# A decayed linear-attention and two-layer expert kernel: states handed on every 64 tokens instead of 128, updates in quarters of the array, last layer by channels

## The chip, the cores and the metric

One core of one Trainium2 chip runs the whole program. The metric is device time in microseconds for one execution. TensorE is PE in the profile, VectorE is DVE, ScalarE is ACT, GpSimd is POOL, and SyncE, which only issues transfers here, is SP.

## The reference, cut to what matters

Two sequences of 768 tokens, 8 heads of 48 channels. A state of 48 x 48 per head decays by a weight per channel at every token:

```python
for t in range(S):
    cur = einsum('bhd,bhe->bhde', u * k[t], v[t])
    y[t] = einsum('bhd,bhde->bhe', r[t], state + cur)
    state = w * state + einsum('bhd,bhe->bhde', k[t], v[t])
x = y as 1536 tokens of 384 channels
for e in range(4):                       # E = 4 experts, FE = 1024
    out += p[:, e] * (relu(x @ w1[e]) @ w2[e])
h = out @ w_in                           # 384 to 2048
return elu(h) @ w_out                    # 2048 to 384
```

## The kernel before, in words

**Attention.** A unit is 256 tokens of two heads (`TW`, `NU` = 24 units): six tiles of 256 tokens, four pairs of heads in each; three tiles ("thirds" below) make one sequence. A unit has two chunks of 128 tokens (`CH`). Within a chunk the effect of earlier tokens on later ones is made by levels of blocks of 4, 8, 16, 32, 64 and 128 tokens (`LV`, L29): at each level the keys of the first half of a block meet the queries of its second half. VectorE scales keys and queries by powers of the decay (`keys`, `queries`, L483 to L500), TensorE makes the scores (L806, one matmul per level and head, two heads in two halves of the array, rows and columns 0 and 64), VectorE masks them (L510, L516), and TensorE multiplies them with the values (`output`, L829, L839). Tokens' own and direct predecessors' terms come through `local` (L820). What lies before the chunk comes through a state: `update` (L794, L802) multiplies scaled keys with values for both heads at once, contraction 128, output 112 x 96 (the off-diagonal blocks are not used), one matmul per chunk, none for the last chunk of a sequence; VectorE's `state` (L519, L526, L529) decays and adds; `output` reads the state with one matmul of 128 columns per head and chunk (L849), none for the first chunk of a sequence.

**Evacuation.** The result is split into a high part (ScalarE, L684) and a low part (VectorE, L538). Every product of the dense layers is made of three fp32r matmuls, high with high, high with low, low with high (`three`, L788, lines L790 to L792).

**First expert beside attention.** From unit 4 on (`LAG`), each unit carries two steps of the first expert's first layer (`first_step`, 9 matmuls of 256 columns) and two of its second (`second_step`, 9). The order on TensorE is written out by hand in the loop at L896: second step, first step, update, second step, first step, local, output, scores of the next unit. From unit 24 to 28 only the steps are left. At a tile's end VectorE multiplies the sums with the gates (`sums`, L560, L567 and L570), after the low parts (`low_step`, L554, L556) and keys of that unit; the next tile's first `second_step` waits for it.

**Experts 1 to 3 and the last two layers** go in tiles of 512 tokens. A step of the first layer is 9 matmuls of 512 columns (weights stationary). A step of the second layer is, for experts, three outputs by channels with 512 columns; for the last layer it is token-major: four outputs of 128 tokens, moving 384 columns, 12 matmuls (L929). ScalarE's exponential of each step is L715, its relu L711. VectorE adds the four parts (L662 to L668), SP stores them (L384).

**Order of transfers.** SP issues all transfers in program order (L323 to L389): per unit `load_rk` (two), `load_nat` (two: rows, and the predecessors' shifted copy of 64 rows), `load_vl` (one), and six moves of the last pair's channels per tile (`move_tail`). GpSimd makes the scaled keys for the states, the queries' products and the values (L402 to L447), and later the low part of weights (L396).

Two waits that matter here, the update's and local's:

```python
pe.wait_ge(ks_done, u + 1)                    # update, L796
pe.wait_ge(st_done, states_to(2 * u - 1))
pe.wait_ge(xlo_done, u)
pe.wait_ge(vq_done, u + 1)                    # local, L824
pe.wait_ge(st_done, states_to(2 * u + 1))
```

## Time and profile before

| | |
|---|---|
| three runs | 725.43, 725.68, 726.09 us, median 725.68 |
| profiled execution | 724.71 us, its span 722.9 us |
| PE busy | 707.0 us, 98% (5777 matmul instructions) |
| PE's weight loads | 625.1 us, 86% |
| DVE, ACT, POOL busy | 341.1, 174.5, 200.0 us |

A matmul's length in the profile includes its way through the array, so neighbours overlap. An fp32 matmul shows as two instructions. `arena` is the shared buffer of attention's tiles. "x48" merges neighbours of one group in the timeline; the length is then from the first's start to the last's end.

### The profile page before, as it was taken

What the parts mean: (1) busy time and instruction counts of PE and PEld (TensorE: products, weight loads), DVE (VectorE), ACT (ScalarE), POOL (GpSimd) and SP (SyncE); (2) the same over time, 40 slices, a digit from 0 to 9 for tenths busy, and PEclk for the clock granted to TensorE, in tenths of its full rate; (3) what the DMA queues carried; (4) which work ended last, traced back from release to release, by engine and by line L of the source; (5) the groups of instructions that cost most, each with busy time, mean ns of one, the idle gap of its engine ahead of it and who ended that gap; (6) DMA issues with size and microseconds to landing.
All of it is one profiled execution on the core that took longest, in us unless ns stands there. A gap on an engine that the chain in (4) does not pass through costs nothing.

```text
span 722.9 us, 14694 instructions
## 1 busy us (share of the span) xinstructions
PE 707.0 (98%) x5777; PEld 625.1 (86%) x5777; DVE 341.1 (47%) x803; ACT 174.5 (24%) x305; POOL 200.0 (28%) x252
## 2 busy tenths in 40 slices
PE   7799999999989999999999999999999999999997
PEld 4699999999988888888888888888789999898987
DVE  7867776667422132332413142432465455645444
ACT  1231111111124110231111321213342324422231
POOL 7897654555316000260000430003500004400000
PEclk9999999999999999999999999999999999999999
DMA  8846544434145000030000220001400001001001
GB/s 232 238 136 213 172 136 118 131 111 130 29 138 169 1 0 0 24 129 20 0 0 0 87 87 0 0 0 42 132 1 0 0 0 65 23 0 44 11 32 44
DMA packets 26446, 48.73 MB, mean 67 GB/s; under 512 B 3824, under 2 KB 13856, under 8 KB 26272
## 3 DMA queue, kind: packets, MB, share of 16 engines
q1 hardware_dynamic: 26400, 48.10, 21.8%
q8 instruction: 31, 0.51, 0.3%
q14 instruction: 15, 0.12, 0.1%
HBM read 44.53 MB, written 2.38 MB: 65 GB/s over the span
## 4 chain that ended last, share of the span: by engine, by line
PE 95%; DVE 2%; issue 1%; DMA 1%; SPq 0%; ACT 0%; DVEq 0%
PE psW L790 10%; PE psW L792 9%; PE psW L791 9%; PE psH L790 8%; PE psH L792 8%; PE psH L791 8%; PE psA L792 6%; PE psA L791 6%; PE psA L790 6%; PE psY L839 5%; PE psA L815 4%; PE psY L792 3%; PE psY L791 3%; PE psY L790 3%; PE psY L849 1%; PE psP L790 1%
## 5 line engine op out<-in xcount | busy, mean ns | idle before, releaser
L396 POOL TENSOR_TENSOR w_lo<-raw,w_hi 128x768 fp32r<-128x768 f32 x48 | 90.3, 1894 | 358.1 <-ACT w_hi L689 358.1
L790 PE MATMUL psH<-x,w_hi 128*128 (+1 forms) x324 | 111.4, 344 | 0.9 <-issue 0.9
L792 PE MATMUL psH<-x,w_lo 128*128 (+1 forms) x324 | 111.5, 344 | 0.0
L791 PE MATMUL psH<-x,w_hi 128*128 (+1 forms) x324 | 111.5, 344 | 0.0
L790 PE MATMUL psW<-h_hi,w_hi 128*128 128x256 f32 (+1 forms) x288 | 100.9, 351 | 2.0 <-DVE acc L570 2.0
L791 PE MATMUL psW<-h_lo,w_hi 128*128 128x256 f32 (+1 forms) x288 | 97.0, 337 | 0.0
L792 PE MATMUL psW<-h_hi,w_lo 128*128 128x256 f32 (+1 forms) x288 | 97.0, 337 | 0.0
L618 DVE SCALAR_TENSOR_TENSOR h_lo<-psA,h_hi 128x512 fp32r<-128x512 f32 x36 | 24.9, 692 | 102.1 <-ACT h_hi L711 102.1
L792 PE MATMUL psA<-x,w_lo 128*128 x180 | 70.4, 391 | 0.0
L791 PE MATMUL psA<-x,w_hi 128*128 x180 | 70.3, 391 | 0.0
L790 PE MATMUL psA<-x,w_hi 128*128 x180 | 70.0, 389 | 0.0
L790 PEld LDWEIGHTS psH<-x,w_hi 128*128 128x128 f32 x324 | 61.8, 191 | 7.8 <-issue 1.2
L792 PEld LDWEIGHTS psH<-x,w_lo 128*128 128x128 f32 x324 | 61.8, 191 | 7.1
L791 PEld LDWEIGHTS psH<-x,w_hi 128*128 128x128 f32 x324 | 61.8, 191 | 6.6
L790 PEld LDWEIGHTS psW<-h_hi,w_hi 128*128 128x128 f32 x288 | 54.6, 190 | 9.8 <-issue 3.0
L791 PEld LDWEIGHTS psW<-h_lo,w_hi 128*128 128x128 f32 x288 | 54.8, 190 | 5.6
L792 PEld LDWEIGHTS psW<-h_hi,w_lo 128*128 128x128 f32 x288 | 54.8, 190 | 5.6
L618 DVE SCALAR_TENSOR_TENSOR h_lo<-psH,h_hi 128x512 fp32r<-128x512 f32 x36 | 24.7, 690 | 67.3 <-ACT h_hi L711 67.1
L711 ACT ACTIVATE h_hi<-psH 128x512 fp32r<-128x512 f32 x36 | 21.5, 598 | 115.9 <-PE psH L792 115.9
L658 DVE TENSOR_TENSOR h_lo<-arena,h_hi 128x512 fp32r<-128x512 f32 x48 | 33.4, 696 | 33.0 <-ACT h_hi L717 33.0
L693 ACT ACTIVATE h_hi<-psH 128x256 fp32r<-128x256 f32 x48 | 18.5, 384 | 120.3 <-PE psH L792 120.3
L651 DVE TENSOR_SCALAR arena<-arena 128x512 f32<-128x512 f32 x48 | 22.8, 474 | 51.2 <-ACT arena L715 51.2
(117 smaller groups left out, 1257.1 us busy)
## 6 DMA issues: line engine op xcount, KB each, us to landing
raw<-in_w_units SPq DMA_DIRECT2D x48, 384.0 KB, 3.1
arena<-in_rows SPq DMA_DIRECT2D x20, 288.0 KB, 2.9
arena<-in_v_l SPq DMA_DIRECT2D x20, 288.0 KB, 4.1
arena<-p_scratch SPq DMA_DIRECT2D x1, 2304.0 KB, 8.4
out<-acc SPq DMA_DIRECT2D x12, 192.0 KB, 1.9
arena<-in_k_t SPq DMA_DIRECT2D x20, 112.0 KB, 2.0
arena<-in_r_t SPq DMA_DIRECT2D x20, 112.0 KB, 2.2
arena<-in_rows SPq DMA_DIRECT2D x20, 96.0 KB, 3.2
```

The lines of the kernel that those rows point to most:

```text
L396: nc.gpsimd.tensor_tensor(w_lo[:, f, :], raw[:, f % RAW, :], w_hi[:, f, :].bitcast(F32), ALU.subtract).then_inc(w_done, 1)
L618: nc.vector.scalar_tensor_tensor(out=h_lo[:, f % RING, :], in0=psH[f % RING][:, 0:TT], scalar=0.0, in1=h_hi[:, f % RING, :].bitcast(F32), ...
L651: nc.vector.tensor_scalar(neg[:, s, :], ex[:, s, :], 1.0, -1.0, ALU.min, ALU.add).then_inc(neg_done, 1)
L658: nc.vector.tensor_tensor(h_lo[:, f % RING, :], elu[:, s, :], h_hi[:, f % RING, :].bitcast(F32), ALU.subtract).then_inc(hlo_done, 1)
L693: nc.scalar.activation(h_hi[:, j % RING, 0:TW], psH2[j % 2][:, 0:TW], ACT.Relu).then_inc(hhi_done, 1)
L711: nc.scalar.activation(h_hi[:, f % RING, :], psH[f % RING][:, 0:TT], ACT.Relu).then_inc(hhi_done, 1)
L790: pe.matmul(o, a_hi, b_hi, start=start, stop=False, skip_group_check=True)
L791: pe.matmul(o, a_hi, b_lo, start=False, stop=False, skip_group_check=True)
L792: return pe.matmul(o, a_lo, b_hi, start=False, stop=stop, skip_group_check=True)
L815: mm = pe.matmul(psA[a % 2][HB * hd:HB * (hd + 1), l * HB:(l + 1) * HB], kc[rows, u % 2, l, cols], rs[rows, u % 2, l, cols], start=True, s ...
L839: mm = pe.matmul(second(y[HP * hd:HP * hd + D, :], b), vl[home(u)][rows, (l * 2 + c) * D:(l * 2 + c + 1) * D], am[rows, a % 2, l * HB:(l + ...
L849: mm = pe.matmul(y[rows, :], st[rows, g, s % 3, hd * D:(hd + 1) * D], r0[rows, u % 2, c * CH:(c + 1) * CH], start=False, stop=True, skip_g ...
```

## The change

- `SC` = 64: a state is handed on every 64 tokens, four parts per unit. The level of 128 goes, five are left (`LV`), scores and masks are 320 columns wide, the table of powers ends at 64.
- `update` makes four parts, each head by itself: 8 matmuls with contraction 64, output 48 x 48, each in one quarter of the array. Even parts go to `psY`, odd ones to another bank, which from unit 5 on is `psA[0]` behind the scores; so the update then also waits for the mask of the unit's first chunk. VectorE does four chained state updates of 48 columns per unit, `st` has five slots without the unused blocks, and `output` reads a state for each half chunk and head with 64 columns.
- The shifted copy of rows now is by halves of 64: `load_nat` has three transfers, and 12 clears of 32 rows replace six of 64 rows. `ks` needs no clear; the clear of `vq` moves to VectorE.
- The last layer is by channels, as the experts' second layers: 9 matmuls of 512 columns, three additions of 512 and three stores per tile; the output is transposed on the host.
- In the first unit of a tile, both second steps come before the update, and both first steps after it. `sums` moves ahead of the low parts and keys of its unit.
- The warm-up matmuls write three banks in turn instead of one.

```diff
-LV = [4, 8, 16, 32, 64, 128]
+LV = [4, 8, 16, 32, 64]
...
+        def added(u, i):
+
+            c, odd = divmod(i, 2)
+            bank, at = (psY, TW) if not odd else (psW2[0], 0) if u <= LAG else (psA[0], LW)
+            return bank[:, at + c * D:at + (c + 1) * D]
...
-                sp.dma_start(nat[b][HB:P, K_BEFORE:, :].rearrange("p a s -> p (a s)"),
-                             nat_rows[v, 0:HB, K_NOW * CW:]).then_inc(nat_in[b], 16)
+                for p in range(0, P, SC):
+                    sp.dma_start(nat[b][p + HS:p + SC, K_BEFORE:, :].rearrange("p a s -> p (a s)"),
+                                 nat_rows[v, p:p + HS, K_NOW * CW:]).then_inc(nat_in[b], 16)
...
             for b in range(EARLY):
-                nc.gpsimd.memset(nat[b][0:HB, K_BEFORE:, :], 0.0).then_inc(padded, 1)
-            nc.gpsimd.memset(ks[:, :, :, :], 0.0).then_inc(padded, 1)
-            nc.gpsimd.memset(vq[:, :, :, :, :], 0.0).then_inc(padded, 1)
+                for p in range(0, P, SC):
+                    nc.gpsimd.memset(nat[b][p:p + HS, K_BEFORE:, :], 0.0).then_inc(padded, 1)
...
+            def states(u):
+                g = u % GP
+                dve.wait_ge(u_mm, u + 1)
+                for i in range(PARTS):
+                    s = part(u, i)
+                    if s == LAST:
+                        continue
+                    new = added(u, i)[0:DP, :]
+                    if s == 0:
+                        ins = nc.vector.tensor_copy(st[:, g, 1, :], new)
+                    else:
+                        dve.wait_ge(st_done, states_to(u, i - 1) if i else states_to(u - GP))
+                        ins = nc.vector.scalar_tensor_tensor(
+                            out=st[:, g, (s + 1) % (PARTS + 1), :], in0=st[:, g, s % (PARTS + 1), :],
+                            scalar=pw[:, g:g + 1, SC:SC + 1].rearrange("p g n -> p (g n)"), in1=new,
+                            op0=ALU.mult, op1=ALU.add)
+                    ins.then_inc(st_done, 1)
...
                 if u + 1 < NU:
                     queries(u + 1)
+                t, r = divmod(u - LAG - 1, GP)
+                if t >= 0 and r == GP - 1:
+                    sums(t)
                 for i in range(2):
...
-                t, r = divmod(u - LAG - 1, GP)
-                if t >= 0 and r == GP - 1:
-                    sums(t)
...
-            for _ in range(n):
-                pe.matmul(psW2[1][:, :], flat[:, 0:P], flat[:, 0:512], start=True, stop=True)
+            for i in range(n):
+                pe.matmul((psW2[0], psY, psA[0])[i % 3][:, :], flat[:, 0:P], flat[:, 0:512], start=True, stop=True)
...
             def update(u):
...
+                if u > LAG:
+                    pe.wait_ge(am_done, 2 * u + 1)
                 for c in range(2):
-                    if chunk(2 * u + c)[4] < LAST:
-                        pe.matmul(psY[0:DP, TW + c * D2:TW + (c + 1) * D2], ks[:, u % 2, c, 0:DP],
-                                  nat[home(u)][:, V_NOW, c * D2:(c + 1) * D2], start=True, stop=True,
-                                  skip_group_check=True).then_inc(u_mm, 1)
+                    for swap in range(2):
+                        for i in range(2):
+                            hd = i ^ swap
+                            if part(u, 2 * c + i) < LAST:
+                                mm = pe.matmul(added(u, 2 * c + i)[HP * hd:HP * hd + D, :],
+                                               ks[SC * i:SC * (i + 1), u % 2, c, hd * D:(hd + 1) * D],
+                                               nat[home(u)][SC * i:SC * (i + 1), V_NOW,
+                                                            c * D2 + hd * D:c * D2 + (hd + 1) * D],
+                                               start=True, stop=True, skip_group_check=True)
+                mm.then_inc(u_mm, 1)
...
+                for i in range(2):
+                    s = part(u, 2 * c + i)
+                    if s:
+                        for hd in range(2):
+                            rows = slice(HP * hd, HP * hd + D)
+                            mm = pe.matmul(y[rows, SC * i:SC * (i + 1)], st[rows, g, s % (PARTS + 1), :],
+                                           r0[rows, u % 2, c * CH + SC * i:c * CH + SC * (i + 1)],
+                                           start=False, stop=True, skip_group_check=True)
...
             for u in range(KS):
                 j = 2 * (u - LAG)
-                for i in range(2):
-                    if j + i >= 2:
-                        second_step(j + i - 2)
-                    if 0 <= j < JS:
-                        first_step(j + i)
-                    if i == 0 and u < NU:
-                        update(u)
+                tile_start = u % GP == 0
+                second_step(j - 2)
+                if tile_start:
+                    second_step(j - 1)
+                else:
+                    first_step(j)
+                if u < NU:
+                    update(u)
+                if tile_start:
+                    first_step(j)
+                else:
+                    second_step(j - 1)
+                first_step(j + 1)
...
-                if token_major:
-                    for s in range(NS):
...
-                        mm = three(psW[s - 1][:, 0:DM], h_hi[:, r, cols], h_lo[:, r, cols],
-                                   w_hi[:, f, KT * P:UW], w_lo[:, f, KT * P:UW], f == 0, f == U8 - 1)
...
+                for o in range(KT):
+                    if f == 0:
+                        pe.wait_ge(w_free, KT * v + o + 1)
+                    cols = slice((KT + o) * P, (KT + o + 1) * P)
+                    mm = three(psW[o][:, 0:TT], w_hi[:, f, cols], w_lo[:, f, cols],
+                               h_hi[:, r, :], h_lo[:, r, :], f == 0, f == U8 - 1)
```

## Rows read from the trace of the kernel before

**Rows 1.** The chain that ended last, by engine (the page).

```profile
PE 95%; DVE 2%; issue 1%; DMA 1%; SPq 0%; ACT 0%; DVEq 0%
```

**Rows 2.** Windows: stretch, then busy us of PE, PEld, DVE, ACT, POOL; PEclk; DMA.

```profile
26.00:29.40 3.40, 3.40 (x68) 3.40 (x64) 2.02 (x10) 0.80 (x3) 2.28 (x4) 0.50 1.04 280
...
207.00:210.20 3.20, 3.20 (x17) 3.20 (x17) 0.27 (x1) 0.39 (x1) 0.00 (x0) 0.50 0.02 5
```

**Rows 3.** Timeline of PE, state reads and scores: start us, length us (xcount together).

```profile
140.07 0.39 PE L849 MATMUL psY<-arena,st 48*48 48x128 f32 x4
140.29 1.56 PE L815 MATMUL psA<-arena 48*64 48x64 f32 x48
141.78 0.39 PE L790 MATMUL psW<-h_hi,w_hi 128*128 128x256 f32 x1
142.01 0.28 PE L791 MATMUL psW<-h_lo,w_hi 128*128 128x256 f32 x1
```

**Rows 4.** Timeline of PE, update, local part and outputs of unit 17.

```profile
143.92 0.28 PE L792 MATMUL psH<-x,w_lo 128*128 128x256 f32 x1
144.04 0.54 PE L802 MATMUL psY<-arena,ks 128*112 128x96 f32 x4
...
144.57 0.28 PE L791 MATMUL psW<-h_lo,w_hi 128*128 128x256 f32 x1
...
146.60 0.38 PE L826 MATMUL psY<-ident,vq 128*128 128x128 f32 x2
146.92 0.87 PE L839 MATMUL psY<-am,arena 64*48 64x64 f32 x24
147.62 0.39 PE L849 MATMUL psY<-arena,st 48*48 48x128 f32 x4
```

**Rows 5.** Timeline of DVE and PE, masks, update and states of unit 16.

```profile
133.74 1.02 DVE L516 TENSOR_TENSOR am<-psA,lmask 128x384 f32<-128x384 f32 x2
...
135.60 0.54 PE L802 MATMUL psY<-arena,ks 128*112 128x96 f32 x4
...
136.18 0.75 DVE L529 SCALAR_TENSOR_TENSOR st<-st,pw,psY 112x96 f32<-112x96 f32 x2 [1.42 <-PE psY L802]
```

**Rows 6.** Timeline of the start, SP's queue and PE's weight loads.

```profile
3.08 0.59 SPq L304 DMA_DIRECT2D arena<-in_rows  x1
...
8.07 0.39 PEld L891 LDWEIGHTS psH<-ident,acc 112*128 112x128 f32 x4 [1.60 <-DMA ident<-in_ident]
```

**Rows 7.** Timeline of unit 3, masks, update, first state.

```profile
30.23 1.02 DVE L516 TENSOR_TENSOR am<-psA,lmask 128x384 f32<-128x384 f32 x2
30.34 0.60 PE L802 MATMUL psY<-acc,ks 128*112 128x96 f32 x4
...
31.17 0.25 DVE L526 COPY st<-psY 112x96 f32<-112x96 f32 x1
```

**Rows 8.** Timeline around the last change of tile; in brackets idle before and releaser.

```profile
200.60 0.36 PE L790 MATMUL psH<-x,w_hi 128*128 128x256 f32 x1 [0.53 <-issue]
...
203.78 0.28 PE L792 MATMUL psH<-x,w_lo 128*128 128x256 f32 x1
...
204.51 0.42 DVE L556 SCALAR_TENSOR_TENSOR h_lo<-psH,h_hi 128x256 fp32r<-128x256 f32 x1 [1.73 <-ACT h_hi L693]
204.85 0.68 DVE L567 TENSOR_TENSOR acc<-psW,pb 128x512 f32<-128x512 f32 x1
205.45 0.41 DVE L570 TENSOR_TENSOR acc<-psW,pb 128x256 f32<-128x256 f32 x1
...
206.01 0.36 PE L790 MATMUL psW<-h_hi,w_hi 128*128 128x256 f32 x1 [1.95 <-DVE acc L570]
```

**Rows 9.** Two ScalarE lines, expert and last stage: length ns, first and last start.

```profile
L711 ACT ACTIVATE h_hi<-psA x36: 598/598/600, 229.1 to 511.1; 128x512 fp32r<-128x512 f32 x36
...
L715 ACT ACTIVATE arena<-psA x24: 590/599/600, 526.2 to 712.9; 128x512 f32<-128x512 f32 x24
```

**Rows 10.** Timeline of the end, VectorE's last addition.

```profile
719.34 0.56 DVE L668 TENSOR_TENSOR acc<-acc,psY 128x384 f32 x1
```

More of the change, by code:

```diff
@@ L22 @@
 CH = 128
+SC = CH // 2
 TW = 2 * CH
@@ L70, in chunk, with part, states_to @@
     t, q = divmod(u, GP)
-    return u, c, t, q, 2 * (t % THIRDS) + c
-def states_to(a):
-    return sum(chunk(i)[4] < LAST for i in range(a + 1))
+    return u, c, t, q
+def part(u, i):
+    return PARTS * (u // GP % THIRDS) + i
+def states_to(u, i=PARTS - 1):
+    return sum(part(*divmod(n, PARTS)) < LAST for n in range(PARTS * u + i + 1))
 def home(v):
@@ L270, in made @@
         def made(G, t):
-            v = t - NT - T_LEAD
-            return KT * (v + 1) if not isinstance(G, int) or G < E else (
-                KT * NT * (E - 1) + NS * (v + 1 - NT * (E - 1)))
+            return KT * (t - NT - T_LEAD + 1)
         block = ctx.enter_context(nc.Block())
@@ L517, in mask @@
                     am_done, 1)
-            def state(a):
-                u, c, t, g, s = chunk(a)
-                if s == LAST:
-                    return
-                dve.wait_ge(u_mm, states_to(2 * u + 1))
-                new = psY[0:DP, TW + c * D2:TW + (c + 1) * D2]
-                if s == 0:
-                    ins = nc.vector.tensor_copy(st[:, g, 1, :], new)
-                else:
-                    dve.wait_ge(st_done, states_to(a - 1 if c else a - 2 * GP + 1))
-                    ins = nc.vector.scalar_tensor_tensor(
-                        out=st[:, g, (s + 1) % 3, :], in0=st[:, g, s % 3, :],
-                        scalar=pw[:, g:g + 1, CH:CH + 1].rearrange("p g n -> p (g n)"), in1=new,
-                        op0=ALU.mult, op1=ALU.add)
-                ins.then_inc(st_done, 1)
+            def states(u):
[15 more added lines that the diff above has]
+                    ins.then_inc(st_done, 1)
             def evacuate(u):
@@ L820, in local @@
             def local(a):
-                u, c, t, g, s = chunk(a)
+                u, c, t, g = chunk(a)
                 y = psY[:, c * CH:(c + 1) * CH]
@@ L841, in output @@
                                        am[rows, a % 2, l * HB:(l + 1) * HB],
-                                       start=False, stop=(l == 0 and s == 0), skip_group_check=True)
-                if s:
-                    if c == 0:
-                        pe.wait_ge(r0_done, u + 1)
-                    pe.wait_ge(st_done, states_to(a - 1 if c else a - 2 * GP + 1))
-                    for hd in range(2):
-                        rows = slice(HP * hd, HP * hd + D)
-                        mm = pe.matmul(y[rows, :], st[rows, g, s % 3, hd * D:(hd + 1) * D],
-                                       r0[rows, u % 2, c * CH:(c + 1) * CH],
-                                       start=False, stop=True, skip_group_check=True)
+                                       start=False, stop=(l == 0 and part(u, 2 * c) == 0),
+                                       skip_group_check=True)
+                if c == 0:
+                    pe.wait_ge(r0_done, u + 1)
+                for i in range(2):
[6 more added lines that the diff above has]
+                                           start=False, stop=True, skip_group_check=True)
                 mm.then_inc(o_mm, 1)
             def first_step(j):
+                if not 0 <= j < JS:
+                    return
                 t, f = divmod(j, U8)
@@ L870, in second_step @@
             def second_step(j):
+                if not 0 <= j < JS:
+                    return
                 t, f = divmod(j, U8)
@@ L986, in tokens @@
     def tokens(a):
-        return a.reshape(NU, 2, 2, HB, 2, D).transpose(0, 4, 3, 2, 1, 5).reshape(NU, P, CW)
+        return a.reshape(NU, 2, 2, 2, HS, 2, D).transpose(0, 3, 5, 4, 2, 1, 6).reshape(NU, P, CW)
     def level(a, b):
```

117 lines of the change are left out of this document (52 added, 65 removed).

## The prediction, made before the changed kernel ran

> **What bounds the kernel now.** I first read the chain that ended last: TensorE holds 95% of it [rows 1]. So whatever shortens TensorE's stream counts in full, and work of the other engines counts only where TensorE waits for it. The reader is to see in the rows of TensorE that a busy engine is not a fast one: the length given for a matmul holds its way through the array, and what it costs is the distance to the start of the next. All prices of TensorE below are such distances.
>
> Then I asked where the chain is not TensorE. The windows show its clock at half (0.50, the lower level of 1.2 GHz) twice: from 26 to 29.4 us and from 207 to 210.2 us [rows 2]. The second fall comes right after TensorE stood idle for 1.95 us, waiting for VectorE's two products with the gates [rows 8]. In the first units, before the expert matmuls begin, TensorE waits in each for ScalarE and VectorE [rows 7]; from there to the last unit the waits show none of TensorE's.
>
> **Shorter levels.** One of six levels goes. Scores lose 4 matmuls per unit and outputs 4. Each fp32 matmul is two instructions (48 for 24 scores [rows 3]), so 16 instructions go. Twenty-four output instructions take 0.70 us, from 146.92 to 147.62 [rows 4], 0.029 us each; that is 64 columns with two heads side by side. Gain 16 x 0.029 = 0.47 us per unit. VectorE also loses two level products and a sixth of each mask per unit, which is hidden and serves as cover.
>
> **Reading the states.** Before, 4 instructions of 128 columns per chunk take 0.22 us (140.07 to 140.29 [rows 3]). After, 8 of 64 columns at 0.029 us take 0.23: 0.02 us more per unit. In the first quarter-sequence unit of each head (8 units, 4 of them in the start) the first chunk now needs one pair, 4 x 0.029 = 0.12 us.
>
> **Updates in quarters.** Now 4 instructions plus the return to the expert matmuls take 0.53 us from 144.04 to the second expert matmul at 144.57; one expert matmul of 256 columns takes 0.12 (143.92 to 144.04), so the update costs 0.41 us [rows 4]. Afterwards it is 16 instructions of 48 columns, two of them in different halves at any time. No row has this form. Scaled by columns, one takes 48/64 x 0.029 = 0.022 us (0.020 if the columns alone count); unscaled it is 0.029. I take 0.027, near the row in the same manner of packing, since a fixed part does not shrink: 0.43 us.
>
> The array is also entered and left in quarters between whole-array matmuls. Leaving after the scores: 48 x 0.029 from 140.29 ends at 141.68, the next starts at 141.78, and its successor comes 0.23 instead of 0.12 us later [rows 3]: about 0.2 us. Entering: 0.32 us from the first of two transposes to the first small matmul [rows 4], of which at least 0.11 belongs to them, so 0 to 0.21; I take 0.1. The new update costs 0.43 + 0.3 = 0.73 us, 0.32 more than now. Bounds: 0.32 us in all (16 x 0.020, no price of changing), 0.09 less than now, and 16 x 0.029 + 0.42 = 0.88, 0.47 more. An ordinary unit so wins 0.47 - 0.02 - 0.32 = 0.13 us. In the last third, where before half of the update was left out (0.25 us) and now only an eighth (0.67), it wins 0.03; in the first third 0.01. Over the 20 units beside expert work (8 ordinary, 8 of the last third, 4 of the first) this is 1.04 + 0.24 + 0.04 = **1.3 us won**, with the bounds 8 won and 2 lost. The gain of a dropped level is nearly used up by the change of packing.
>
> The row says 64 columns in 0.029 us and nothing on 48. The Trainium skill (TensorEngine Tiling (Array Packing), Instruction Overhead) says that a matmul of one column has the latency of one of 60. Taken as an estimate, 60 cycles of 2.4 GHz are 25 ns, 0.40 us for the 16, and the sum would be 0.6 us lower over 20 units; it speaks against any gain from 48 columns over 60.
>
> **The waits that are added.** The update now waits for the mask of its first chunk too. In unit 16 the masks begin at 133.74 and take 1.02 us for both; the update starts at 135.60 [rows 5]. So 1.3 us or more of cover, with the expert steps between as the cover; scores are shorter by 0.23 and take that from it. Behind this wait stand, on TensorE, the update, the next expert steps and the local part; they do not stop. The four state updates of VectorE are chained. Two of 96 elements take 0.75 us, one being 0.31, so they start 0.44 apart [rows 5]. At half the width I take 0.05 off each, by the 256 elements between the two gate products, 0.68 and 0.41 us [rows 8]: 3 x 0.39 + 0.26 = 1.43 us, 0.68 more. The local part waits for them. With 18 expert matmuls between (18 x 0.12 = 2.16 us) that is covered by some 0.6 us.
>
> **The start.** There no expert matmul covers anything. Masks and the update end together (30.23 + 1.02 and 30.34 + 0.60), and the states start at 31.17 [rows 7]. The longer chain of states costs 0.65, the output gives back 0.23 - 0.13 = 0.10: 0.55 us for each of units 0 to 3, 2.2 us. Unit 4 has only half the cover (9 expert matmuls): 0.4 us. Loading the token rows takes three transfers instead of two. The identity's is queued behind them on SP, whose issue of one takes 0.59 [rows 6]; TensorE waits for that transfer at 8.07: I take 0.5 us. GpSimd's six more half-height clears (it loses two other clears) end before the rows land, and cost nothing; if they did not, the products would be some 1 us late. VectorE takes over one clear while it waits for an input. The later transfers of rows are waited for by GpSimd alone, over 5 us ahead of TensorE. **3.1 us lost** in all; bounds 0.5 (if only the transfer counts) and 5.
>
> **The change of tile.** At unit 24 no attention is left as cover. TensorE stands 0.53 us before the first step of the new tile at 200.60 (it waits for the last heads' evacuation), and 1.95 us before 206.01 for the gate products [rows 8]. The new order puts both last second steps of the old tile first, which covers the former, and VectorE's gate products before the low parts, so that they run beside the new first steps. Next is then the low part: from the last matmul of a first step at 203.78 to the end of the low part at 204.51 + 0.42 is 1.15 us, with 0.15 more till TensorE starts, against 1.2 us for the next first step [rows 8]. So 0.1 us of waiting stays. The clock should not fall: 3.4 us at half rate do the work of 1.7 [rows 2]. Together 0.53 + 1.95 - 0.1 + 1.7 = **4.1 us won**. At units 8, 12, 16 and 20 the same order changes nothing, since neither wait shows there; the gate products delay the low parts by 1.1 us, which are needed over 4 us later. If the clock falls anyway, 2.4 are won; at worst nothing.
>
> **The last layer.** Twelve matmuls of 384 columns become nine of 512: the same columns, three fewer starts. In the expert stage, all of 512 columns, 69 units last from 229.1 to 511.1, 4.087 us each; in the last one 45 last from 526.2 to 712.9, 4.149 each [rows 9]. The full difference would be 48 x 0.062 = 3.0 us. From 4.087/18 = 0.227 us for 512 columns, 0.213 are columns at 2.4 GHz, so a start costs 0.014 and three of them over 48 units 2.0 us. I take **2.0 won**, bounds 0 and 3. The end pays a little: the last addition grows from 0.56 [rows 10] to about 0.69, and its store from 192 to 256 KB: 0.2 us lost.
>
> **Sum.** + 3.1 - 1.3 - 4.1 - 2.0 + 0.2 = -4.1 us. The profiled execution took 724.71 us (span 722.9), so 720.6 for it; the median of the runs is 725.68, and from it the forecast is 721.6.
>
> **Rivals.**
> *Quarters one after another (slower).* If the small updates did not run side by side, one instruction could take what a read of 128 columns takes now, 0.055 us [rows 3]. In all 24 units this adds 0.028 x 16 x 24 = 10.8 us: 732.4. It decides from 0.041 us per instruction on. For it: the rows halves and column halves are crossed in the second half of the burst, which no row shows. Against: scores and outputs, also two heads in different quarters, take half of it. Chance 0.12.
> *Changing the packing is free at this place, and 48 columns take 48 columns' time.* Then the update is below today's, and 0.41 x 20 = 8.2 us more are won: 713.4. For it, the gaps at 141.78 and 146.92 may belong to the operands there (a transpose before, another number format behind). Against: the present update also changes format and loses little. Chance 0.12.
> *The start loses more.* TensorE idles longer in each of the first four units, so its clock may be at half for two more stretches such as 26 to 29.4 [rows 2], 1.7 us each: 725.0. Chance 0.12.
> *The stall at the change of tile stays*, since something else, the moved rows or the low part, is as late, and the clock falls as before: 725.7, that is, no change. Against: the working above leaves 0.1 us. Chance 0.08.
> The forecast itself, 719 to 724.2, has 0.56.
>
> **How the numbers follow.** A measurement of this kernel can tell 0.2%, 1.5 us, from no change. Faster: nearly all of the forecast, the free packing, and part of the third rival, 0.72. Within: the rest of the third, the fourth, 0.14. Slower: the first rival and a start at its bound, 0.14. The range of 715.5 to 726.5 leaves out most of the free packing and the first rival.
>
> **What the profile after should show.** No idle of TensorE around the last change of tile above 0.2 us and no clock of 0.5 there; from a score to the second expert matmul after an update 0.73 + 0.12 us in the place of 0.53; units of some 8.3 us as before; the local part waiting for states in units 0 to 4 alone; the expert matmuls beginning 3 us later than before; units of the last layer at 4.11 us. I am wrong if an update costs over 1 us or under 0.4, or if TensorE waits for a mask or a state beyond unit 4.

## The result, and the profile after

The changed kernel takes 713.95 us (median of 4 runs, 712.72 to 715.32) where the kernel before takes 725.59 us beside it (4 runs, 725.43 to 726.09): a ratio of 0.984, interval 0.982 to 0.986. It won 11.6 us where 4.1 were forecast, and lies 1.5 us under the low end of the range. The two profiled executions took 724.71 and 714.81 us; their spans, 722.9 and 713.0, differ by 9.9 us, and that is what can be divided up; the other 1.7 us of the 11.6 lie between these two executions and the medians. I divide it at four points of TensorE's stream that both kernels have: the start of the local part of units 4 and 23, and the first relu and the first exponential that read `psA`, in the expert and in the last stage. The local part of unit u starts after the unit's update and is followed by its outputs and the scores of the next unit, so the distance from one to the next is what a unit costs.

```
                                     before            after             change  forecast
start until local of unit 4          38.50             41.01              +2.5    +3.1
unit 4 to unit 23 (19 units)         158.01            154.01             -4.0    -1.3
unit 23 to first psA relu            32.6              28.1               -4.5    -4.1
expert stage, to first psA exp       297.1             297.1               0.0     0
last stage, psA exp first to last    186.7             183.3               -3.4    -2.0
from there to the end                10.0              9.5                -0.5    +0.2
sum                                  722.9             713.0              -9.9    -4.1
one unit: ordinary / last third / first third of a sequence
                                     8.44/8.25/8.22    8.10/8.10/7.98
```

The stage points of the changed kernel, by the lines of ScalarE that answer to [rows 9] (length ns, first and last start):

```profile
L721 ACT ACTIVATE h_hi<-psA x36: 598/598/599, 223.1 to 505.0; 128x512 fp32r<-128x512 f32 x36
...
L725 ACT ACTIVATE arena<-psA x24: 592/598/604, 520.2 to 703.5; 128x512 f32<-128x512 f32 x24
```

The chain that ended last, by engine (the page), reads otherwise than [rows 1]:

```profile
PE 78%; DMA 6%; POOL 6%; DVE 4%; SPq 3%; issue 3%; ACT 1%; POOLq 0%; DVEq 0%
```

TensorE held 95% of it; now transfers, GpSimd, VectorE and SyncE's queue hold 19%. The feed of rows lies on the chain; with the rows issued first (experiment 7) TensorE has 94% again.

**The update in quarters.** The timeline of TensorE around the update of unit 17, which answers to [rows 4]:

```profile
143.17 0.28 PE L803 MATMUL psH<-x,w_lo 128*128 128x256 f32 x1
143.38 0.24 PE L818 MATMUL psY<-arena,ks 64*48 64x48 f32 x1
143.38 0.24 PE L818 MATMUL psA<-arena,ks 64*48 64x48 f32 x1
143.39 0.24 PE L818 MATMUL psY<-arena,ks 64*48 64x48 f32 x1
143.40 0.24 PE L818 MATMUL psA<-arena,ks 64*48 64x48 f32 x1
143.46 0.20 PE L818 MATMUL psY<-arena,ks 64*48 64x48 f32 x1
...
143.57 0.20 PE L818 MATMUL psA<-arena,ks 64*48 64x48 f32 x1
143.70 0.38 PE L801 MATMUL psW<-h_hi,w_hi 128*128 128x256 f32 x1
143.92 0.28 PE L802 MATMUL psW<-h_lo,w_hi 128*128 128x256 f32 x1
```

The reader is to see that the column of lengths (0.24, 0.20) says nothing of the price: the 16 small instructions begin within 0.20 us, 0.013 us apart on average. They come in fours: four start within 0.02 us, the next four 0.04 to 0.08 us later. Getting in takes 0.21 us from the last large matmul's start instead of 0.12, so 0.09; getting out takes 0.13 and then 0.22 where two steady starts are 0.12 apart. From 143.17 to 143.92 are 0.75 us; two large matmuls would take 0.24, so the update costs 0.51 us. It cost 0.41, and 0.73 was forecast.

Not all that the change of form costs is packing. The old update was fp32 too, but on the whole array, and behind it stands

```profile
144.37 0.36 PE L790 MATMUL psW<-h_hi,w_hi 128*128 128x256 f32 x1
```

whose successor comes at 144.57 [rows 4], 0.20 us later instead of 0.12. So some 0.08 us of the way out may belong to the number format; no run changes the format or the packing alone.

**The waits of the attention part.** GpSimd's wait for its rows, from the waits of the whole kernel (us in total, times, longest); in the kernel before, the same wait is 46.6 us in 16 times:

```profile
POOL rk L418 <- DMA arena<-in_rows: 52.7, 16, 4.3
```

and the one unit beside expert work where TensorE stops (timeline of VectorE and TensorE, unit 20):

```profile
167.50 0.89 DVE L524 TENSOR_TENSOR am<-psA,lmask 128x320 f32<-128x320 f32 x2
...
168.14 0.21 PE L818 MATMUL psY<-arena,ks 64*48 64x48 f32 x1 [0.40 <-DVE am L524]
```

The mask is late there because GpSimd's products are, and these because their rows are:

```profile
163.12 0.59 POOL L418 TENSOR_TENSOR rk<-arena 128x192 f32<-128x192 f32 x1 [4.26 <-DMA arena<-in_rows]
```

**The start** (windows: stretch, then busy us of PE, PEld, DVE, ACT, POOL; PEclk; DMA), to be read beside [rows 2]:

```profile
13.50:16.90 3.40, 3.40 (x72) 3.40 (x70) 2.06 (x9) 0.37 (x1) 3.26 (x7) 0.50 1.00 279
20.00:26.00 6.00, 3.80 (x120) 3.31 (x115) 5.75 (x25) 1.73 (x4) 4.44 (x8) 1.00 1.06 303
29.40:36.00 6.60, 5.06 (x98) 4.64 (x94) 4.45 (x18) 1.12 (x3) 6.40 (x10) 0.59 0.34 96
36.00:40.00 4.00, 4.00 (x47) 3.91 (x44) 3.46 (x14) 0.38 (x1) 4.00 (x5) 0.50 0.50 152
```

TensorE's clock stands at half, 1.2 GHz, from 13.5 to 16.9 us and again in the stretches from about 30.6 to 40.8 us, 13.6 us in all against 3.4 in the old kernel's start. In the stretch between them, from 20 to 26 us, TensorE worked 3.80 of 6.00 us. From 36 to 40 us it was busy all the time at half clock, so this stretch alone costs 2.0 us.

**The change of tile** at unit 24, VectorE and then TensorE (the idle brackets of [rows 8] are what to look for):

```profile
199.13 0.69 DVE L577 TENSOR_TENSOR acc<-psW,pb 128x512 f32<-128x512 f32 x1 [0.34 <-PE psW L803]
199.74 0.42 DVE L580 TENSOR_TENSOR acc<-psW,pb 128x256 f32<-128x256 f32 x1
```

```profile
199.29 0.28 PE L801 MATMUL psH<-x,w_hi 128*128 128x256 f32 x1
...
201.47 0.39 PE L801 MATMUL psW<-h_hi,w_hi 128*128 128x256 f32 x1
201.69 0.28 PE L802 MATMUL psW<-h_lo,w_hi 128*128 128x256 f32 x1
```

Neither the first step of the new tile (199.29) nor its first second step (201.47) has idle before it: the gate products run at 199.13 to 200.16 beside the new first steps. What is left of the stall is the wider distance behind 201.47, 0.22 instead of 0.12 us.

**The last layer** in the changed kernel:

```profile
540.57 0.39 PE L801 MATMUL psY<-h_hi,w_hi 128*128 128x512 f32 x1
540.79 0.39 PE L802 MATMUL psY<-h_lo,w_hi 128*128 128x512 f32 x1
541.02 0.39 PE L803 MATMUL psY<-h_hi,w_lo 128*128 128x512 f32 x1
```

Starts are 0.227 us apart. In the kernel before, the same stage shows this:

```profile
560.29 0.39 PE L790 MATMUL psA<-x,w_hi 128*128 x1
...
562.37 0.33 PE L790 MATMUL psP<-w_hi,h_hi 128*128 128x384 f32 x1
...
564.48 0.39 PE L790 MATMUL psH<-x,w_hi 128*128 x1
```

Nine first-layer matmuls take 2.08 us (560.29 to 562.37) and the twelve of 384 columns 2.11 (to 564.48); in the changed kernel nine of 512 columns take 9 x 0.227 = 2.04 in either place. So the matmuls that the change does not touch were slower too, by 0.04 us in nine.

### The profile page after: what moved, and what is told of

The parts are those of the page before. It is cut to its first block, busy times and chain, and to the rows that moved or that the text cites. A ratio compares the mean times of both kernels' runs of the same rounds, so it can differ in the third digit from the quotient of the medians.

```text
span 713.0 us, 14539 instructions
## 1 busy us (share of the span) xinstructions
PE 698.1 (98%) x5713; PEld 597.4 (84%) x5713; DVE 338.3 (47%) x797; ACT 174.1 (24%) x306; POOL 201.2 (28%) x256
## 4 chain that ended last, share of the span: by engine, by line
PE 78%; DMA 6%; POOL 6%; DVE 4%; SPq 3%; issue 3%; ACT 1%; POOLq 0%; DVEq 0%
PE psW L801 9%; PE psW L803 8%; PE psW L802 8%; PE psH L801 7%; PE psH L803 7%; PE psH L802 7%; DMA arena<-in_rows 6%; PE psA L803 6%; PE psA L802 6%; PE psA L801 6%; PE psY L803 4%; PE psY L802 4%; PE psY L801 4%; PE psY L858 2%; PE psA L834 1%
## 5 line engine op out<-in xcount | busy, mean ns | idle before, releaser
L801 PE MATMUL psW<-h_hi,w_hi 128*128 128x512 f32 (+1 forms) x384 | 138.2, 360 | 1.9 <-DVE h_lo L668 1.9
L803 PE MATMUL psW<-h_hi,w_lo 128*128 128x512 f32 (+1 forms) x384 | 134.1, 349 | 0.0
L802 PE MATMUL psW<-h_lo,w_hi 128*128 128x512 f32 (+1 forms) x384 | 134.0, 349 | 0.0
L801 PEld LDWEIGHTS psW<-h_hi,w_hi 128*128 128x128 f32 x384 | 72.3, 188 | 15.1 <-issue 2.7
L802 PEld LDWEIGHTS psW<-h_lo,w_hi 128*128 128x128 f32 x384 | 72.4, 189 | 9.3
L803 PEld LDWEIGHTS psW<-h_hi,w_lo 128*128 128x128 f32 x384 | 72.4, 188 | 9.3
L721 ACT ACTIVATE h_hi<-psA 128x512 fp32r<-128x512 f32 x36 | 21.5, 598 | 103.0 <-PE psA L803 103.0
```

Source lines behind the costliest of these rows:

```text
L721: nc.scalar.activation(h_hi[:, f % RING, :], psH[f % RING][:, 0:TT], ACT.Relu).then_inc(hhi_done, 1)
L801: pe.matmul(o, a_hi, b_hi, start=start, stop=False, skip_group_check=True)
L802: pe.matmul(o, a_hi, b_lo, start=False, stop=False, skip_group_check=True)
L803: return pe.matmul(o, a_lo, b_hi, start=False, stop=stop, skip_group_check=True)
```

## The experiments

Ten more kernels ran, and the changed one again (experiment 5). "Unit" is an ordinary unit, measured by the distance of local parts; the changed kernel has 8.10 us. Experiments 4, 8, 10 and 11 are one execution each; where several ran, the ratio is to the kernel before on the same chip.

**1. The new order alone**, in the kernel before.

```diff
+                t, r = divmod(u - LAG - 1, GP)
+                if t >= 0 and r == GP - 1:
+                    sums(t)
                 for i in range(2):
...
-                    if j + i >= 2:
-                        second_step(j + i - 2)
...
+                second_step(j - 2)
+                if tile_start:
+                    second_step(j - 1)
+                else:
+                    first_step(j)
+                if u < NU:
+                    update(u)
...
```

> The kernel before with the new order of steps in a tile's first unit and the earlier gate products, nothing else. My theory, from the two traces (local part of unit 23 to the first step of expert 1: 4.4 us shorter after): the two idle stretches of 0.53 and 1.95 us and the half clock behind them go, 4.1 to 4.4 us, so about 721.3 us. Rival: the stall went because the whole attention stage became shorter and its inputs earlier; then the order alone brings under 1.5 us, over 724.

Measured: 720.1 us (4 runs, 719.74 to 720.24), ratio 0.993, interval 0.991 to 0.996. Units keep their 8.44, 8.25 and 8.22 us. From the local part of unit 23 (196.47) to the first relu from `psA` (224.8) are 28.3 us, 32.6 before: 4.3 us won, all of it in this place, and no clock below 1.00 from 200 to 212 us. The term of 4.1 us stands.

**2. The last layer by channels alone**, in the kernel before.

```diff
-                    for s in range(NS):
...
-                        mm = three(psW[s - 1][:, 0:DM], h_hi[:, r, cols], h_lo[:, r, cols],
-                                   w_hi[:, f, KT * P:UW], w_lo[:, f, KT * P:UW], f == 0, f == U8 - 1)
...
+                for o in range(KT):
...
+                    mm = three(psW[o][:, 0:TT], w_hi[:, f, cols], w_lo[:, f, cols],
+                               h_hi[:, r, :], h_lo[:, r, :], f == 0, f == U8 - 1)
```

> The kernel before with its last layer by channels, nothing else. My theory, from the traces (a unit of the last stage 4.149 us before, 4.073 after, 48 units, and the end 0.5 us shorter): 3.6 to 4.1 us, so about 721.7 us. Rival: only the fixed part of three matmul starts goes, as predicted, 2.0 us less a longer end of 0.2, so about 723.8 us.

Measured: 720.79 us (7 runs, 719.68 to 721.94), ratio 0.995, interval 0.993 to 0.997. The stage, from the view of ScalarE's exponential in this kernel:

```profile
L713 ACT ACTIVATE arena<-psA x24: 592/598/598, 525.1 to 708.4; 128x512 f32<-128x512 f32 x24
```

183.3 us where [rows 9] give 186.7, and 9.5 us from there to the end where they leave 10.0: 3.9 us won, not 1.8. This execution also has the old order and yet no fall of the clock at the change of tile:

```profile
200.00:212.00 12.00, 9.52 (x78) 9.17 (x77) 3.47 (x8) 2.15 (x6) 0.00 (x0) 1.00 0.55 198
```

TensorE idles as before (9.52 busy of 12.00), the clock stays at 1.00. From the local part of unit 23 (196.96) to the first relu from `psA` (228.1) are 31.1 us here, 32.6 with the fall and 28.3 in experiment 1. So of the 4.3 us the order is worth 2.8 without a fall, where 2.4 were forecast, and the clock's 1.5 (1.7 forecast) are won only where it fell.

The attention part is untouched here, and yet two of its units are too long, 8.57 and 9.33 us for 8.25 and 8.22. TensorE waits in the longer one for the gate products, and VectorE before that for GpSimd, whose rows came late:

```profile
104.30 0.60 POOL L405 TENSOR_TENSOR rk<-arena 128x192 f32<-128x192 f32 x1 [4.15 <-DMA arena<-in_rows]
106.04 0.55 DVE L504 TENSOR_REDUCE q<-rk 128x8 f32<-128x384 f32 x1 [1.18 <-POOL rk L409]
109.18 0.35 PE L788 MATMUL psW<-h_hi,w_hi 128*128 128x256 f32 x1 [1.08 <-DVE acc L568]
```

So waits that start at the rows come in some executions of the old units too; the profile of the kernel before happened to have none.

**3. The update in halves**: both heads at once, contraction 64, 96 columns, 8 instructions, each in one half of the rows.

```diff
-                    for swap in range(2):
-                        for i in range(2):
-                            hd = i ^ swap
-                            if part(u, 2 * c + i) < LAST:
-                                mm = pe.matmul(added(u, 2 * c + i)[HP * hd:HP * hd + D, :],
-                                               ks[SC * i:SC * (i + 1), u % 2, c, hd * D:(hd + 1) * D],
...
+                    for i in range(2):
+                        if part(u, 2 * c + i) < LAST:
+                            mm = pe.matmul(added(u, 2 * c + i)[0:DP, :], ks[SC * i:SC * (i + 1), u % 2, c, 0:DP],
...
```

> The changed kernel with updates of both heads at once in a half of the array's rows (64 rows, 112 columns, 96 moving) instead of by head in quarters. Theory: the burst in quarters takes 0.2 us because four matmuls run at once; with halves two do, 8 instructions of 96 columns at 0.04 us, 0.33 us, and the change of packing stays: 0.13 us more per unit, 3 us in all, about 717 us. Rival: the gain over my forecast lies in the change of packing, not in the burst, and then it is as fast as the changed kernel, 714. If row halves did not run side by side: 0.4 us more per unit, about 724.

Measured: 718.65 us (4 runs, 715.86 to 721.07), ratio 0.990, interval 0.987 to 0.993; unit 8.35. TensorE there:

```profile
148.17 0.28 PE L807 MATMUL psH<-x,w_lo 128*128 128x256 f32 x1
148.38 0.33 PE L820 MATMUL psY<-arena,ks 64*112 64x96 f32 x1
148.38 0.33 PE L820 MATMUL psA<-arena,ks 64*112 64x96 f32 x1
148.55 0.26 PE L820 MATMUL psY<-arena,ks 64*112 64x96 f32 x1
148.65 0.26 PE L820 MATMUL psY<-arena,ks 64*112 64x96 f32 x1
...
149.16 0.28 PE L806 MATMUL psW<-h_lo,w_hi 128*128 128x256 f32 x1
```

They go in pairs, later pairs 0.10 apart, 0.05 per instruction of 96 columns: two at a time. In quarters it is 0.013 for half the columns, so four at a time. The update costs 0.99 - 0.24 = 0.75 us here, 0.24 more than in quarters, and the unit says the same (0.25); I had expected 0.13, with 0.04 us per instruction. VectorE's chain of state updates has its old width of 96 here:

```profile
141.06 0.32 DVE L542 SCALAR_TENSOR_TENSOR st<-st,pw,psA 112x96 f32<-112x96 f32 x1
141.41 0.32 DVE L542 SCALAR_TENSOR_TENSOR st<-st,pw,psY 112x96 f32<-112x96 f32 x1
```

**4. The kernel before without its level of 128.**

```diff
-LV = [4, 8, 16, 32, 64, 128]
+LV = [4, 8, 16, 32, 64]
```

> The kernel before without the level of 128 tokens: leaves out the contribution of a chunk's first half of tokens to its second half, and no state makes up for it. Theory: an ordinary unit (8.44 us) becomes 0.47 us shorter, 16 instructions of 0.029 us, 7.97, and the whole about 10 us faster, near 715. Rival: units are then paced by the feed of rows through SP and GpSimd, whose round took 7.8 to 8.9 us in the changed kernel, and stay at some 8.1 us.

Measured, one execution: 716.61 us, 7.8 less than the 724.4 of the kernel before; ordinary units mostly 7.99, so 0.45 less, as the 0.47 of the prediction. But two units at the first change of tile are longer, 8.69 and 8.93 among neighbours of 7.79. There TensorE waits 0.68 us before its first first-layer step and 1.10 us for the gate products. These are the two waits of the old order, as in experiment 2, and not the new wait for a mask.

**5. The changed kernel again, and 6. with its TensorE kept busy in the start**: two matmuls of 128 columns before the updates of units 1 to 4 and five after those of units 0 to 3, whose results nothing reads.

```diff
+            def keep_warm(n):
+                for i in range(n):
+                    pe.matmul(psW2[1][:, 0:P], ident[:, :], ident[:, :], start=True, stop=True)
...
+                if 1 <= u <= LAG:
+                    keep_warm(2)
                 if u < NU:
                     update(u)
+                if u < LAG:
+                    keep_warm(5)
```

> The changed kernel once more, beside the two variants of this call. Its runs so far lay between 712.7 and 715.3 us, the profiled one with 10.2 us of half clock in units 3 and 4. I expect the same width, median near 713.5, and that a profile with less half clock in the start is a faster one.

> The changed kernel with small matmuls into a free bank while TensorE waits in units 0 to 4 (two before each update, five of 0.21 us after it). Theory: the spread of the runs and some 1 to 2 us of the start are the half clock that TensorE's idle brings there; then no half clock after unit 0, median near 712, all runs within 1 us. Rival: the start is paced by VectorE and the feed, and the clock there costs nothing: same median, or 1 us slower by the added work.

Measured: 712.97 us again (5 runs, 711.47 to 715.2), ratio 0.983, interval 0.980 to 0.985; with the added matmuls 712.43 us (5 runs, 711.7 to 714.07), ratio 0.982, interval 0.980 to 0.984. Windows of the start, the unchanged one first:

```profile
17.00:26.00 9.00, 6.81 (x127) 5.84 (x129) 7.97 (x33) 1.73 (x4) 6.72 (x13) 0.64 1.05 298
26.00:36.00 10.00, 8.46 (x184) 8.15 (x182) 6.48 (x26) 3.03 (x6) 8.56 (x13) 0.67 0.58 159
```

```profile
10.00:26.00 16.00, 15.41 (x347) 13.56 (x348) 14.83 (x60) 2.10 (x5) 13.77 (x26) 1.00 1.04 296
26.00:36.00 10.00, 9.24 (x217) 8.20 (x214) 7.83 (x29) 3.03 (x6) 9.47 (x13) 1.00 0.58 154
```

With the matmuls the clock stays at 2.4 GHz, and the local part of unit 4 starts at 37.77 us instead of 39.11 here and 41.01 in the first profile, 1.3 and 3.2 us earlier. Both of these had 13.6 us at half clock, so it counts where the fall lies; in the profile of experiment 10 a fall of 3.4 us leaves the start at 37.70. Between the medians of the two kernels nothing can be told: their ratios agree. The runs with the added matmuls do not lie within 1 us either, as I had expected, but within 2.4: the waits that start at the rows are still there, with a unit of 8.55 and one of 8.47 us in the profile.

**7. Rows issued first.** SP issues the token rows of unit k ahead of the keys and queries of unit k+1, which wait for a buffer that GpSimd frees.

```diff
             for k in range(4, NU):
                 if k >= EARLY:
+                    load_nat(k)
                     if k + 1 < NU:
                         load_rk(k + 1)
-                    load_nat(k)
```

> The changed kernel with SP issuing a unit's rows ahead of the next unit's keys and queries, from unit 6 on. Theory: the round of feed (GpSimd's queries, SP, rows landing, GpSimd's products) at the changes of tile made the masks late at unit 20 and TensorE wait 0.40 us there, and nothing else; so units of 8.10 us without an exception, 0.4 us faster. Rival: the rows wait for another thing (their buffer), and nothing changes.

Measured: 712.33 us (5 runs, 711.01 to 712.37), ratio 0.981, interval 0.979 to 0.983. No unit from 4 on is over 8.11 us. GpSimd's idle time, by the view of its first product:

```profile
  DMA arena<-in_rows: 9.0, 7
```

9.0 us in 7 waits where the changed kernel has 52.7 in 16. The profile of experiment 5 had three long units (9.59, 8.29, 8.36), 2.1 us over 8.10 or 7.98. This order takes such waits away; by the intervals its gain over experiment 5 is not shown.

**8. One half after the other**: the quarters in another sequence.

```diff
-                    for swap in range(2):
-                        for i in range(2):
-                            hd = i ^ swap
+                    for i in range(2):
+                        for hd in range(2):
```

> The changed kernel with the order of the eight small matmuls of an update changed: per 64 tokens head 0 then head 1, so that neighbours share the half of the rows, instead of the crossed order. Theory: four quarters run at once whatever the order, and 16 instructions stay at 0.013 us each: an ordinary unit stays at 8.10 us. Rival: two in a row on the same half of rows follow one another, and the burst grows from 0.20 to 0.33 us or more: 8.23 us and above.

Measured, one execution: 713.67 us, unit 8.10; the burst from 142.43 to 142.61. The sequence makes no difference here.

**9. Experiments 6 and 7 together.**

> The changed kernel with both variants: small matmuls in TensorE's waits of units 0 to 4, and rows issued first. Theory: no half clock in the start and no waits for masks, each worth 0.4 us to 2 us by the runs before; median near 711, spread under 1.5 us. Rival: the filling matmuls cost in the start what the clock gives back, and it is no faster than the rows first alone, 712.3.

Measured: 710.94 us (5 runs, 710.13 to 711.47), ratio 0.980, interval 0.978 to 0.983, beside 725.4 us for the kernel before (9 runs, 722.71 to 726.79). No unit from 4 on is over 8.11 us, the clock from 10 to 40 us is 1.00, the local part of unit 4 starts at 37.91. This is the lowest median of the study, below both kernels; against experiment 5 the intervals of the ratios still overlap, though not one of its five runs is above the fastest of that one's.

**10. The burst twice** in every update, 16 more small instructions.

```diff
-                for c in range(2):
+                for c in (0, 1, 0, 1):
```

> The changed kernel with every update's eight matmuls issued twice in a row (same operands, same result). Theory: a small instruction costs 0.013 us in such a burst: 16 more are 0.20 us per unit, an ordinary unit goes from 8.10 to 8.30 us. Rival, the prediction's price of 0.027 us: 8.53 us. If what I took for the price of changing the packing grew with the burst, it would be in between.

Measured, one execution: 715.37 us, unit 8.28, 0.18 more. 0.18/16 is 0.011 us each.

**11. The burst in two**, half of it before and half after the middle expert step, so that the array changes its form twice as often for the same instructions.

```diff
                 second_step(j - 2)
+                if u < NU:
+                    update(u, 0)
                 if tile_start:
...
                 if u < NU:
-                    update(u)
+                    update(u, 1)
```

> The changed kernel with the update in two bursts of four matmuls, one ahead of the middle step of 9 expert matmuls, one behind it. Theory: entering and leaving the small packing costs 0.3 us each time, beside a burst of 0.2: an ordinary unit goes from 8.10 to 8.40 us. Rival: the burst only hides in the last large matmul's way through the array, and leaving costs nothing of its own: 8.10 to 8.20 us. The first burst waits for the mask earlier by 1.1 us, so units at a change of tile may wait for it on top.

Measured, one execution: 719.0 us, unit 8.44, 0.34 more for one more way in and out:

```profile
136.03 0.28 PE L803 MATMUL psW<-h_hi,w_lo 128*128 128x256 f32 x1
136.24 0.24 PE L818 MATMUL psY<-arena,ks 64*48 64x48 f32 x1
...
136.34 0.20 PE L818 MATMUL psA<-arena,ks 64*48 64x48 f32 x1
136.48 0.39 PE L801 MATMUL psW<-h_hi,w_hi 128*128 128x256 f32 x1
136.70 0.28 PE L802 MATMUL psW<-h_lo,w_hi 128*128 128x256 f32 x1
```

## Why the prediction was wrong, step by step

The sign came out as forecast, the size did not: 7.5 us of the gain were unforeseen, 5.8 of them in the two profiled executions. Of these the units carry 2.7, the last layer and the end 2.1, the start 0.6 and the change of tile 0.4. The main failed step is the price of the small instructions, the second the last layer; the start was too dear as well, and part of that is hidden by the clock.

**The price of a small instruction.** The step that failed is "Updates in quarters": 0.027 us each, with a low bound of 0.020 "if the columns alone count". The bound was the error: it took over from the scores that two run at a time, although four quarters were in use. Had I scaled the same row by columns and by places, 0.029 x 48/64 x 2/4 = 0.011 would have come out; measured are 0.013 in the trace and 0.011 by experiment 10. The burst so costs 0.20 instead of 0.43 us. Ways in and out were 0.3 us in the sum and are 0.3 in experiment 11 (0.34, packing and number format together). The level gave 0.45 for 0.47 (experiment 4). An ordinary unit by the corrected term: -0.47 + 0.02 + 0.10 = -0.35, measured -0.34; a unit of the last third -0.15, where -0.03 was forecast, one of the first third -0.24 for -0.01. Seven, eight and four such distances give -4.5 us, and 0.6 is lost again at waits (below): -4.0.

The Trainium skill (TensorEngine Tiling (Array Packing), Instruction Overhead) puts an overhead of about 60 cycles on each matmul. My estimate from it, 0.40 us for the 16 one after another, does not hold for quarters: 0.20 was measured, and the measurement decides. The same page of the Trainium skill (Key Properties) says that a change of tiling mode drains TensorE. The trace agrees in so far as a way in and out costs 0.34 us in experiment 11; that TensorE runs empty in between, no row shows.

**The start.** Forecast +3.1 us, of which 2.6 was longer chains and 0.5 the identity's transfer. In the profiled execution it is +2.5, which comes near by luck, since much of it has another reason: with the clock kept up by added matmuls, the local part of unit 4 starts at 37.77 (experiment 6) and 37.91 (experiment 9). The old start without a fall, in the profile of experiment 2, has it at 37.51; [rows 2] cost the old one 1.7 us of its 38.50, which makes 36.8. So the start without the clock is 0.3 to 1.1 us longer, not 3.1. Two terms were wrong by rows after: the state updates

```profile
24.16 0.20 DVE L536 COPY st<-psY 112x48 f32<-112x48 f32 x1
24.39 0.26 DVE L539 SCALAR_TENSOR_TENSOR st<-st,pw,psW 112x48 f32<-112x48 f32 x1
24.69 0.27 DVE L539 SCALAR_TENSOR_TENSOR st<-st,pw,psY 112x48 f32<-112x48 f32 x1
24.99 0.27 DVE L539 SCALAR_TENSOR_TENSOR st<-st,pw,psW 112x48 f32<-112x48 f32 x1
```

are 0.30 apart, not 0.39, so four take 1.10 us, not 1.43. The 0.05 for the width was right: at 96 elements they are 0.35 apart in experiment 3. What did not carry over is the 0.44 of [rows 5]. There each update has a wait of its own for TensorE's update besides the one for its predecessor, and the new chain has that wait once; no run tries this alone. The identity's transfer was issued 0.33 us later (4.04 for 3.71), but did not come later: TensorE's matmul with it starts at 7.66, against 8.07 in [rows 6]. I put the rest of the +2.5 down to the clock; the stretch from 36 to 40 us shows 2.0 us of it. That is the third rival, "the start loses more", in its mechanism; it had 0.12 and gave 725.0, since it sat upon a start that was too dear.

How much of it an execution has, its mean granted clock tells. The nine runs of the changed kernel have 0.990 to 0.995, which is some 7 to 14 us at half clock (an estimate, 713 us times twice what is missing). The four at 0.990 and 0.993 took 714.37 to 715.32 us, the five at 0.995 711.47 to 713.09. Of 28 runs of the kernel before beside the experiments, the nine at 0.999 or 1.000 have a median of 723.29 us, the ten at 0.995 and below 726.5. So the changed kernel falls to half clock in every run, and its 11.6 us are what is left after that. The clock is not all that varies: experiment 6, at 0.999 or 1.000 in all five runs, still ran from 711.7 to 714.07, and long units of up to 1.5 us too much come and go in the profiles, in experiment 2 with the old attention part too.

**The last layer.** Forecast 2.0 us won and 0.2 lost at the end; 3.4 won and 0.5 won at the end, the same in experiment 2 to 0.1 us. The step that failed is the price of three starts at 0.014 us, which leaves out what a change between the two kinds of matmul costs. A tile has five groups of twelve small ones and one of 36; they took 2.106 (mean of ten groups from 590 to 650 us) and 6.27 us where nine and 27 of 512 columns take 2.04 and 6.12: (5 x 0.066 + 0.15) x 6 tiles = 2.9 us. The six groups of first-layer matmuls in a tile, five of nine and one of 27, took 2.08 and 6.16 for 2.04 and 6.12: 6 x 0.04 x 6 = 1.4 us. Of these 4.3 us, 0.7 are given back in the changed kernel, most of it where TensorE waits for VectorE's low part between two tiles:

```profile
609.20 0.50 PE L801 MATMUL psW<-h_hi,w_hi 128*128 128x512 f32 x1 [0.47 <-DVE h_lo L668]
```

The end, forecast 0.2 us longer, is 0.25 shorter: from the last matmul's start to the end of the span are 3.84 us instead of 4.09. The addition did grow, from 0.56 to 0.69 us, but SyncE now issues three stores instead of four, and the last one 0.2 us behind its addition instead of 0.7. Together this is the 3.9 us. Why a group of 512 columns goes slower behind one of 384 is open. Weights and activations also change places between the two forms, and no run separates this from the number of columns.

My upper bound of 3.0 rested on a misread row. The 45 units of [rows 9] start with an exponential that comes late: ScalarE runs it at 526.20, while the last matmul of its input starts at 522.90. From tile to tile the first-layer groups start at 552.02 and 585.38 us, 33.36 us for eight units, 4.17 each and not 4.149. In the changed kernel it is 32.64, 4.08 each, as in the expert stage: 48 x 0.09 = 4.3 us.

**The change of tile.** Forecast 4.1, measured 4.5 in the changed kernel and 4.3 alone; the fourth rival is out. Of this, 1.5 us is the clock's, and that hangs on the execution, as experiment 2 shows.

**The waits that are added.** "They do not stop" held for most units, not for all: TensorE waits 0.40 us for a mask at unit 20, beyond unit 4, which the prediction had named as a sign of being wrong; in other profiles it waits up to 0.75 us for a mask and, in experiment 5, 1.17 us for the inputs of its scores. The chain is SP's order, then the rows, then GpSimd's products, then VectorE. At unit 20 the rows are there at 163.12, 5.0 us before the update at 168.14, so the lead of "over 5 us" that I had taken for cover is about what the work between them needs. Experiment 7 takes these waits away. That the shorter units alone brought them is not shown: experiment 2 has 1.08 us of such a wait with the old units, where it ends at the gate products.

**The other rivals.** Quarters one after another (732.4) is out by the burst. Free packing (713.4) lies within 0.6 us of the measured median and is still wrong in its mechanism: changing costs 0.34 us (experiment 11), and the gain that it promised came from four at a time and from the last layer. A time alone does not choose between theories.

## What to carry to other kernels

When a row is scaled to a new form of packing, scale by the number of places in use as well as by columns, and let the low bound be the one with all of them busy at once. Put small matmuls of another form in one burst, since the way in and out (0.3 us) costs more than 16 of them (0.2). After each gain on the bounding engine, count anew how long a round of the feed takes, in the order in which its queue issues it. Take the length of a stage from the matmuls of the engine that bounds it: a mean over another engine's starts is off when the first of them is late.

## What the runs showed of the hardware that I had not expected

- Four 64 x 48 quarters run at once with two of them in either row half: fp32 instructions of 48 columns start 0.011 to 0.013 us apart, in both sequences that ran; two row halves of 96 columns go in pairs 0.10 us apart.
- In the last layer's old form, behind matmuls of 384 columns, a group of 512-column ones takes 0.04 us more than by itself, whether it has nine (2.08 for 2.04) or 27 (6.16 for 6.12).
- TensorE's clock fell to 1.2 GHz in the start, after stretches such as 20 to 26 us, in which it worked 3.80 of 6.00. With added matmuls (experiments 6 and 9) all ten runs have a mean granted clock of 0.999 or 1.000, without them the nine of the changed kernel have 0.990 to 0.995. At the change of tile 2.5 us of idle in 12 were followed by a fall in one profile and by none in another.
- A chain of VectorE updates of 48 columns goes at 0.30 us each, one of 96 columns at 0.35 (experiment 3); two of 96 with one more wait between them are 0.44 apart.
